# Attention then an MLP: the tails' products with v as two row halves of TensorE, and the softmax division in place

**Trace summary.** The page is one execution under the profiler, slowest core; times in us unless marked ns, Lnnn a source line. Parts: engine busy times, 40 slices in busy tenths (PEclk is TensorE's granted clock), DMA queues, the critical chain, the costliest instruction groups (busy, mean ns, idle before and its releaser), DMA issues.

```text
span 526.5 us, 7304 instructions
## 1 busy us (share of the span) xinstructions
PE 505.1 (96%) x2608; PEld 425.7 (81%) x2608; DVE 348.3 (66%) x554; ACT 254.3 (48%) x379; POOL 155.6 (30%) x120
## 2 busy tenths in 40 slices
PE   0799999999999999999999999999999999999997
PEld 0678888888888888888888878788888888888876
DVE  6957767776777678667865365977665566666550
ACT  3357766776677677766765251222222222222131
POOL 5702154556445553646360220203000000000000
PEclk9999999999999999999999999999999999999999
DMA  8014332434243424333412110010010000000001
GB/s 309 30 27 136 117 133 63 145 121 137 77 141 116 135 81 131 127 115 104 126 43 69 33 32 24 0 54 30 21 40 21 20 22 21 21 20 21 20 31 51
DMA packets 37188, 39.05 MB, mean 74 GB/s; under 512 B 28064, under 2 KB 28064, under 8 KB 35232
## 3 DMA queue, kind: packets, MB, share of 16 engines
q1 hardware_dynamic: 37128, 38.58, 23.0%
q10 hardware_dynamic: 24, 0.00, 0.0%
HBM read 33.63 MB, written 4.79 MB: 73 GB/s over the span
## 4 chain that ended last, share of the span: by engine, by line
PE 89%; DVE 5%; ACT 2%; DMA 1%; issue 1%; SPq 0%; ACTq 0%; POOL 0%; DVEq 0%
PE ps L827 29%; PE ps L854 17%; PE ps L840 17%; PE ps L805 16%; PE ps L778 9%; PE ps L864 3%; DVE nm L585 1%; DMA X<-x_in 1%; DVE X L662 1%; DVE stats L643 0%; DVE X L638 0%; ACT X L458 0%; DVE neg_max L623 0%; ACT QK L463 0%; DVE QK L566 0%
## 5 line engine op out<-in xcount | busy, mean ns | idle before, releaser
L585 DVE TENSOR_REDUCE nm<-ps 128x1 fp32r<-128x576 f32 x144 | 108.2, 754 | 73.0 <-PE ps L778 71.3
L827 PE MATMUL ps<-p_main,V 128*128 128x288 f32 x512 | 145.7, 408 | 0.0
L438 ACT ACTIVATE p_main<-ps 128x576 f32<-128x576 f32 x128 | 83.3, 651 | 71.5 <-PE ps L805 70.3
L827 PEld LDWEIGHTS ps<-p_main,V 128*128 128x128 f32 x512 | 90.8, 191 | 14.2 <-ACT p_main L438 0.2
L854 PE MATMUL ps<-w_hi,QK 128*128 128x512 f32 x288 | 101.7, 421 | 0.0
L805 PE MATMUL ps<-QK 128*128 128x288 f32 x320 | 97.9, 387 | 3.4 <-DMA KB<-nm_row 2.9
L840 PE MATMUL ps<-w_hi,KB 128*128 128x512 f32 x288 | 92.8, 392 | 0.0
L778 PE MATMUL ps<-QK 128*128 128x288 f32 x320 | 69.4, 311 | 13.7 <-ACT QK L412 12.2
L805 PEld LDWEIGHTS ps<-QK 128*128 128x128 f32 x320 | 59.1, 191 | 20.4 <-DMA KB<-nm_row 3.3
L805 PE MATMUL ps<-KB 128*128 128x288 f32 x320 | 68.5, 296 | 0.0
L458 ACT ACTIVATE X<-ps,neg_max 128x1024 f32<-128x1024 f32 x18 | 20.1, 1118 | 97.7 <-DVE neg_max L623 97.7
(11 more groups left out here) (70 smaller groups left out, 607.9 us busy)
## 6 DMA issues: line engine op xcount, KB each, us to landing
X<-x_in SPq DMA_DIRECT2D x14, 1152.0 KB, 5.2
V<-v_in SPq DMA_DIRECT2D x32, 160.0 KB, 2.7
inv<-inv_rows SPq DMA_DIRECT2D x16, 288.0 KB
out<-X SPq DMA_DIRECT2D x18, 256.0 KB, 2.0
w_raw<-w_in SPq DMA_DIRECT2D x16, 256.0 KB, 2.7
KB<-nm_row SPq DMA_DIRECT2D x125, 0.5 KB
X<-x_in SPq DMA_DIRECT2D x4, 288.0 KB, 4.8
xT<-x_in SPq DMA_DIRECT2D x1, 1152.0 KB, 9.8
```

Source lines behind the costliest of these rows:

```text
L438: nc.scalar.activation(dst[:, :].rearrange("p (b c) -> p b c", b=2), score_ps[:, :, 0:HALF], ACT.Exp, scale=SCALE).then_inc(exp_done, 1)
L585: nc.vector.tensor_reduce(nm[g][:, at:at + 1], src[:, :, 0:HALF], AX_XY, ALU.max, negate=True)\
L827: ins = nc.tensor.matmul(o_ps[a][:, half, 0:HALF], v, p[:, half * HALF:(half + 1) * HALF], start=(k in (0, 5)), stop=(k in (4, 9)))
```

**Starting point.**

| | before |
|---|---|
| time, median of 3 runs (lowest to highest) | 527.81 us (527.01 to 529.02) |
| the profiled execution's own time | 528.34 us |
| its span in the profile | 526.5 us |
| TensorE matmul busy | 505.1 us, 96% |
| TensorE weight load busy | 425.7 us, 81% |
| VectorE busy | 348.3 us, 66% |
| ScalarE busy | 254.3 us, 48% |
| GpSimd busy | 155.6 us, 30% |
| DMA, mean rate | 74 GB/s, 39.05 MB |
| chain that ended last: TensorE | 89% |
| of it L827, the products with v | 29% |

**Computes.**

```python
q_rot, k_rot = (rotate(q), rotate(k))        # rotary embedding over the halves of D
scores = scale * np.matmul(q_rot, k_rot.transpose(0, 1, 3, 2))
scores = scores - np.max(scores, axis=-1, keepdims=True)
attn = np.exp(scores)
attn = attn / (np.sum(attn, axis=-1, keepdims=True) + 1e-09)
x = np.matmul(attn, v)                        # then heads side by side: 2304 x 512
h = x @ w_in
e = np.exp(h - np.max(h, axis=-1, keepdims=True))
solu = h * (e / (np.sum(e, axis=-1, keepdims=True) + 1e-09))
ln = (solu - mean(solu)) / np.sqrt(var(solu) + 1e-06) * g_ln
out = ln @ w_out
```

**Patch.**

- The tails' products of both heads are made in one function. Each takes the 64 partitions of its own head, of v as of p_tail; the calls alternate between the heads, whose outputs lie in different PSUM banks. v's tail block needs no zeros.
- The raw outputs are moved from oe into xT by three DMAs a pair, and GpSimd divides there with one operation on 128 partitions in place of three on 64. The inverses come back in three DMAs in xT's order in place of one.
- oe has two buffers in place of three.
- ScalarE adds EPS in step 4 of a pair in place of step 8; VectorE's reciprocal and the DMA to DRAM follow within the same pair in place of the next.

```diff
@@ SyncE
+            def move_o(m):
+                c, o = m % 2, oe[m % 2]
+                sp.dma_start(xT[0:D, m, :], o[0:D, 0, :]).then_inc(x_moved[c], 16)
+                sp.dma_start(xT[D:P, m, 0:MAIN], o[D:P, 1, TAIL:S]).then_inc(x_moved[c], 16)
+                sp.dma_start(xT[D:P, m, MAIN:S], o[D:P, 1, 0:TAIL]).then_inc(x_moved[c], 16)
             def inverse_in(m):
...
-                sp.dma_start(inv[:, :], inv_d[m].unsqueeze(1).broadcast_to([2, D, S])).then_inc(inv_in, 16)
+                sp.dma_start(inv[0:D, :], inv_d[m, 0:1, :].broadcast_to([D, S])).then_inc(inv_in, 16)
+                sp.dma_start(inv[D:P, 0:MAIN], inv_d[m, 1:2, TAIL:S].broadcast_to([D, MAIN])).then_inc(inv_in, 16)
+                sp.dma_start(inv[D:P, MAIN:S], inv_d[m, 1:2, 0:TAIL].broadcast_to([D, TAIL])).then_inc(inv_in, 16)
...
             for n in range(PAIRS):
                 if n + 1 < PAIRS:
                     load_v(n + 1)
-                if n >= 2:
-                    inverse_out(n - 2)
                 if n >= 1:
                     sums(n - 1)
+                    move_o(n - 1)
                     load_w(n - 1)
                 if n >= 2:
                     inverse_in(n - 2)
                 if n + 1 < PAIRS:
                     rows_of_a(n + 1)
                 if n + 3 < PAIRS:
                     load_x(n + 3)
+                if 1 <= n < PAIRS - 1:
+                    inverse_out(n - 1)
                 if n + 1 < PAIRS:
                     rows_of_b(n + 1)
@@ GpSimd
             def divide(m):
-                o = oe[m % 3]
-                if m < PAIRS - 4:
-                    pool.wait_ge(sin_done, m + 4)
-                pool.wait_ge(inv_in, m * 16 + 16)
-                nc.gpsimd.tensor_tensor(xT[0:D, m, :], o[0:D, 0, :], inv[0:D, :], ALU.mult).then_inc(x_part, 1)
-                pool.wait_ge(x_part, 2 * m + 1)
-                nc.gpsimd.tensor_tensor(xT[D:P, m, 0:MAIN], o[D:P, 1, TAIL:S], inv[D:P, TAIL:S], ALU.mult)\
-                  .then_inc(x_part, 1)
-                pool.wait_ge(x_part, 2 * m + 2)
-                nc.gpsimd.tensor_tensor(xT[D:P, m, MAIN:S], o[D:P, 1, 0:TAIL], inv[D:P, 0:TAIL], ALU.mult)\
-                  .then_inc(x_done, 1)
-                pool.wait_ge(x_done, m + 1)
+                pool.wait_ge(x_moved[m % 2], uses(m) * 48)
+                pool.wait_ge(inv_in, m * 48 + 48)
+                nc.gpsimd.tensor_tensor(xT[:, m, :], xT[:, m, :], inv[:, :], ALU.mult).then_inc(x_done, 1)
@@ ScalarE
             def take_o(n, a):
                 act.wait_ge(pv_done, PVS * n + 5 * a + 5)
-                if n >= 3:
-                    act.wait_ge(x_done, n - 2)
-                nc.scalar.activation(oe[n % 3][:, a, :].rearrange("p (b c) -> p b c", b=2), o_ps[a][:, :, 0:HALF],
+                if n >= 2:
+                    act.wait_ge(sums_set[n % 2], uses(n - 2) * 32)
+                    act.wait_ge(x_moved[n % 2], uses(n - 2) * 48)
+                nc.scalar.activation(oe[n % 2][:, a, :].rearrange("p (b c) -> p b c", b=2), o_ps[a][:, :, 0:HALF],
                                      ACT.Copy).then_inc(o_taken, 1)
...
                         if s == 4:
+                            add_eps(n - 1)
                             w_high(n - 1)
-                        if s == 8:
-                            add_eps(n - 1)
@@ VectorE
                     if s == 0:
                         low_keys(n + 1, 1)
-                        if n >= 2:
-                            invert(n - 2)
...
+                    if s == 6:
+                        invert(n - 1)
@@ TensorE
+            def weigh_tails(n):
+                c = n % 2
+                if n >= 1:
+                    pe.wait_ge(o_taken, 2 * n)
+                pe.wait_ge(exp_done, STEPS * n + BOTH + 1)
+                for half in range(2):
+                    for a in range(2):
+                        ins = nc.tensor.matmul(o_ps[a][:, half, 0:HALF], V[c][own(a), a, 0, :],
+                                               p_tail[own(a), half * HALF:(half + 1) * HALF],
+                                               start=(a == 1), stop=(a == 0))
+                        if half == 1:
+                            ins.then_inc(pv_done, 1)
+
             def weigh(n, k):
                 c, a = n % 2, k // 5
-                tail = k in (4, 5)
...
-                if k in (0, 5) and n >= 1:
-                    pe.wait_ge(o_taken, 2 * n - 1 + a)
-                if tail:
-                    pe.wait_ge(exp_done, STEPS * n + BOTH + 1)
-                    p, v = p_tail, V[c][:, a, 0, :]
-                else:
-                    j = k if a == 0 else k - 6
-                    pe.wait_ge(exp_done, STEPS * n + (BOTH + 1) * a + j + 1)
-                    p, v = p_main[(8 * n + 4 * a + j) % 3], V[c][:, a, 1 + j, :]
+                if k == 0 and n >= 1:
+                    pe.wait_ge(o_taken, 2 * n - 1)
+                j = k if a == 0 else k - 6
+                pe.wait_ge(exp_done, STEPS * n + (BOTH + 1) * a + j + 1)
+                p, v = p_main[(8 * n + 4 * a + j) % 3], V[c][:, a, 1 + j, :]
                 for half in range(2):
                     ins = nc.tensor.matmul(o_ps[a][:, half, 0:HALF], v, p[:, half * HALF:(half + 1) * HALF],
-                                           start=(k in (0, 5)), stop=(k in (4, 9)))
+                                           start=(k == 0), stop=(k == 9))
                 ins.then_inc(pv_done, 1)
...
                         if s == BOTH + 1:
-                            weigh(n, 4)
-                        weigh(n, s)
+                            weigh_tails(n)
+                        else:
+                            weigh(n, s)
```

More of the change, by code:

```diff
@@ L74, in attention_then_mlp @@
         p_main = [sb(f"p_main{i}", [P, S]) for i in range(3)]
-        oe = [sb(f"oe{c}", [P, 2, S]) for c in range(3)]
+        oe = [sb(f"oe{c}", [P, 2, S]) for c in range(2)]
         sc = [sb(f"sc{c}", [P, S // 64]) for c in range(2)]
@@ L116, in attention_then_mlp @@
         recip_done = sem("recip_done")
-        x_part = sem("x_part")
+        x_moved = [sem(f"x_moved{c}") for c in range(2)]
         x_done = sem("x_done")
@@ L242, in sums @@
             def sums(m):
-                c, o = m % 2, oe[m % 3]
+                c, o = m % 2, oe[m % 2]
                 sp.wait_ge(o_taken, 2 * m + 2)
@@ L292, in _ @@
             sums(PAIRS - 1)
+            move_o(PAIRS - 1)
             inverse_in(PAIRS - 2)
@@ L343, in _ @@
             pool.wait_ge(v_const, 4)
[L344 to L349, removed]
             nc.gpsimd.memset(expo[:, :], -0.5).then_inc(const_done, 1)
@@ L384, in _ @@
                 power(t)
-                if t == 2:
+                if t == 1:
                     divide(PAIRS - 2)
@@ L719, in _ @@
                         low_queries(n + 2, 0)
-            invert(PAIRS - 3)
             dve.wait_ge(score_ready, STEPS * (PAIRS - 1))
@@ L808, in score @@
                 ins.then_inc(score_ready, 1)
+            def weigh_tails(n):
[10 more added lines that the diff above has]
+                            ins.then_inc(pv_done, 1)
             def weigh(n, k):
                 c, a = n % 2, k // 5
-                tail = k in (4, 5)
                 if k == 0:
                     pe.wait_ge(v_loaded[c], uses(n) * 32)
-                    pe.wait_ge(v_const, 8)
+                    pe.wait_ge(v_const, 4)
                     pe.wait_ge(max_taken, STEPS)
-                if k in (0, 5) and n >= 1:
-                    pe.wait_ge(o_taken, 2 * n - 1 + a)
-                if tail:
-                    pe.wait_ge(exp_done, STEPS * n + BOTH + 1)
-                    p, v = p_tail, V[c][:, a, 0, :]
-                else:
-                    j = k if a == 0 else k - 6
-                    pe.wait_ge(exp_done, STEPS * n + (BOTH + 1) * a + j + 1)
-                    p, v = p_main[(8 * n + 4 * a + j) % 3], V[c][:, a, 1 + j, :]
+                if k == 0 and n >= 1:
[3 more added lines that the diff above has]
+                p, v = p_main[(8 * n + 4 * a + j) % 3], V[c][:, a, 1 + j, :]
                 for half in range(2):
                     ins = nc.tensor.matmul(o_ps[a][:, half, 0:HALF], v, p[:, half * HALF:(half + 1) * HALF],
-                                           start=(k in (0, 5)), stop=(k in (4, 9)))
+                                           start=(k == 0), stop=(k == 9))
                 ins.then_inc(pv_done, 1)
```

**Estimate beforehand.** The prediction took TensorE to bound the attention stage: 527.8 us, less 11.7 for overlapping tails' products, plus 0.5 given back for ScalarE, with the moves near 0, about 516.5 us, range 511.5 to 525.

**After the run.** Change in run time: -1.1%.

The changed kernel took 522.74 us (median, 521.85 to 523.28), against 528.07 us for the kernel before on the same chip: a ratio of 0.989, 95% interval 0.988 to 0.991. It is 5.3 us faster; 11.3 had been forecast.

A forecast was written before the change was run, and what follows sets the result against it.

The forecast's parts named there:

- The overlap's own term: Tails' products of all 16 pairs: overlapping row halves save 0.73 us a pair, 11.7 us in all (15.5 with full overlap).
- TensorE bounds the stage: Attention stage: TensorE is busy in all 17.67 us of a pair, so time it sheds comes off the end.
- Five slots of 0.24 us in place of eight: A pair's eight tail instructions: only neighbours of different halves overlap, leaving five slots, 1.21 us, 0.73 saved.
- Times 16: Attention stage: the saving of 0.73 us a pair counts in all 16 pairs, 11.7 us.
- near 0: Queue: three new moves a pair ahead of the maxima's rows, needed only half a pair later, cost about nothing.
- fits narrowly: Two steps around the tails: ScalarE's 3.11 us of work fits in 3.54; up to 1 us given back, 0.5 summed.
- GpSimd's shorter division and the earlier reciprocal are off the path: Attention stage: neither the shorter GpSimd division nor the earlier reciprocal is on the path; no term in the sum.

**Why the prediction was right in its way and wrong in its size.**

The prediction said: TensorE bounds the attention stage, the tails' products (v's products with the last 64 keys of both heads of a pair) overlap in two row halves, 0.73 us fall away in each of 16 pairs, the rest of the change is worth nothing, 516.5 us. The kernel did get faster, by the mechanism named, but by 5.3 us (528.07 to 522.74) and not by 11.3. The main cause of the gain is the overlap: the eight tail instructions of a pair start in four twos 0.24 to 0.35 us apart, and a pair with no other wait (an undisturbed pair) takes 17.09 us in place of 17.67. With the row halves alone the kernel took 522.85 us, with all the rest of the change alone 528.44, no gain. Two steps made the gain small. The overlap's own term was sized at 11.7 us and gave 8.1. And the new moves, three DMAs a pair that were put at nothing, push a weight load back in SyncE's queue: with that load issued ahead of the moves, and nothing else changed, the kernel took 519.62 us, 3.1 less.

**TensorE bounds the stage: right.** An undisturbed pair got shorter by what its tails got shorter by, 0.58 us.

**Five slots of 0.24 us in place of eight, since only neighbours in program order overlap: wrong.** There are four, full overlap, and with the products ordered by head in place of alternating the pair still takes 17.09 us. But the prediction had no price for the change between 128 and 64 rows. It costs 0.39 us a pair: a kernel that changes twice a pair takes 17.48. So 0.97 - 0.39 = 0.58 us came out where 0.73 was forecast. That the two are so near is luck: one error made the gain too small, the other too large.

**Times 16: wrong.** In the first pair VectorE's row maxima set the pace (TensorE stands idle 0.45 us for one right behind the tails), and 0.09 us are gained. In the last, ScalarE has the first exponential of the MLP between two softmax exponentials; TensorE waits 0.68 us and nothing is gained. With that exponential moved behind the last softmax exponential, the 0.68 us went. Fourteen pairs count: 14 x 0.58, about 8.1 us in place of 11.7.

**The moves cost "near 0", since the DMAs of the row maxima behind them are needed only half a pair later: this is the step whose mechanism failed.** The look went to the wrong transfer. Each move takes 0.6 us to issue, and what waits behind them in need is the next block of the MLP's weights. ScalarE waited for it 17.0 us in all in place of 1.3, and since it works in program order, so did the next exponential, in the very steps that the change had shortened. In the longer tail step the same late load cost nothing (528.44 us, with ScalarE still waiting 16.3 us). The prediction found that ScalarE "fits narrowly" by its busy time, 3.11 us in 3.54, and gave back 0.5 us for it. It does fit: with the load first, every pair from the second to the last but one takes 17.09 us. But the sum listed the wrong work. What ScalarE does between the tails' exponential and the next one is its copy of that weight block (0.72 us), which the sum left out; the 1158 ns copy stands only behind the second exponential after it, and the two steps take 3.93 us (173.83 to 177.76), not 3.54. A copy that isn't on the list can't be seen to wait.

**The division's place: not priced.** The change also moved GpSimd's last division but one from tile 2 of the MLP to tile 1, where it runs beside a VectorE product of one column on the path. That took 1.35 in place of 0.15 us and TensorE waited 1.73 in place of 0.54 us. With this division alone put back, the wait was 0.53 us and the kernel took 520.44 us, of which 1.2 us less come from this place and the rest from smaller stalls behind the weight load in that profile. With both last divisions placed behind VectorE's scaling, the kernel with the early weight load went from 519.62 to 518.15 us.

**"GpSimd's shorter division and the earlier reciprocal are off the path": right for these, but the diff held a third thing.** The inverses' broadcast in three DMAs wasn't looked at. In the kernel before the single one ran on two of 16 DMA engines (share 0.13, 51 GB/s), and the division began 8 us after its issue. With the row halves alone that division starts against one of VectorE's differences, which took 1.91 in place of 0.75 us, and the row maxima come late. That kernel took 522.85 us; with the broadcast in two DMAs as well 519.67. In the kernel before the same edit was worth 0.1% (527.84 us), because the long tail step hid most of it. So the rest of the change both gave 3 to 4 us, by the broadcast, and took about 3.7, by the weight load (3.1) and the division's place (0.6 against the kernel before, whose own place cost some tenths too). That the two nearly cancel is chance, and neither was in the forecast.

The balance of the two profiled executions, in us:

| | |
|---|---|
| tails shorter (0.09 in the first pair, 13 x 0.58, 0.59 in the last pair but one, -0.10 in the last) | +8.1 |
| uneven pairs of the kernel before gone | +1.2 |
| stalls behind the late weight load (2.2, and 0.66 in the last pair but one) | -2.9 |
| MLP from its second product to the end | -0.6 |
| before the first tails | -0.8 |
| sum; the spans differ by 526.5 - 521.5 | 5.0 |

The 0.8 us before the first tails isn't the change's: their start lay between 32.9 and 34.8 us in the profiles of all kernels here, with no link to what they changed. What causes it stays open.

**What to carry to other kernels.**

When a DMA is added to a queue, look at everything issued behind it and at what the engine that waits for each does next in program order, not only at the transfer that seems urgent. When a step on the path is shortened, list what it had been hiding; here two faults that cost the long step next to nothing (a broadcast on two DMA engines, a late weight load) each cost about 3 us in the short one. When a sum says that an engine keeps up, list the operations that stand in that stretch in program order, and what each of them waits for. A part of a diff that measures as nothing alone may be what another part needs: run each part alone and without the others.

**What the runs showed of the hardware.**

- Matmuls of 64 rows in the two row halves overlapped fully in float32, in both orders of the program that were tried (four twos 0.24 to 0.35 us apart), but going from 128 rows to 64 and back cost 0.39 us each time (pairs of 17.09 us with one such change, 17.48 with two). The first weight load behind each change started together with its matmul, at 176.28 and 176.97 us in the kernel with two, and not ahead of it.
- A DMA with 2 as its outermost dimension kept two of 16 engines busy at 51 to 53 GB/s, and its user started 8 us after the issue; the same bytes as two DMAs of 64 partitions landed 3.1 us after the issue (median). With three moves ahead of the slow one in the queue, the DMAs of the row maxima behind it came late as well (TensorE waited for them 13.1 us in 13 waits), and the kernel took 15.8 us more.
- A VectorE operation with operands in SBUF that started just behind a GpSimd operation of 1.4 us was held up for most of it: 1.91 in place of 0.75 us for 64x576, and 1.35 in place of 0.15 us for a single column, which ended with GpSimd's operation (324.46 and 324.45 us). The Trainium skill ("SBUF — State Buffer", "Summary: rules for kernel authors") says that a VectorE operation with two SBUF inputs and a GpSimd operation that reads SBUF exclude each other, the later one being blocked until the first ends; the trace agrees.
- The first tails started at 32.9 to 34.8 us, with no link to what was changed. In the changed kernel's profile TensorE's granted clock was 0.50, its 1.2 GHz level, from 22 to 26 us, where the kernel before shows 1.00; no run here tells what decides this.
